# One column buffer widened from 4 to 64 bytes, in an attention and two-layer feed-forward kernel

## The chip, the cores and the metric

The program runs on one core of one Trainium2 chip. The metric is the device time of one execution in microseconds. Before the change it is 1083.17 us, the median of three runs (1083.13, 1083.17 and 1083.59).

A core has five engines with instruction streams of their own: TensorE (PE; its weight loads are listed as PEld), VectorE (DVE), ScalarE (ACT), GpSimd (POOL) and SyncE (SP), which here only issues DMAs. They share an on-chip memory (SBUF) of 128 partitions. A buffer has the same byte address in each partition, and that address is the subject of this case. Matmul results go to a second memory (PSUM).

A matmul has two operands in SBUF. The *stationary* one (at most 128 columns) is loaded by a weight load; the *moving* one (here 512, 256 or fewer columns of 4 bytes) is then streamed past it. The weight load of the next matmul runs beside the stream of the present one.

## The reference

Four batches of eight heads with 576 positions of 64 numbers go through causal softmax attention; a second, linear term reads a memory matrix `M_prev`, and a gate per head mixes both. The result, as 2304 rows of 512, goes through two feed-forward layers, 512 to 2048 to 512 each:

```python
local = softmax(causal(q @ k.T / 8)) @ v
q_p = phi(q)                                   # x + 1 above zero, exp(x) below
mem_out = (q_p @ M_prev) / (q_p @ z_prev + 1e-6)
x = g * mem_out + (1 - g) * local              # g = sigmoid(beta), per head

h = x @ w_in                                   # layer 1
g = where(h >= 1, h, where(h <= -1, 0, (h + 1)**2 / 4))
x = g @ w_out
h = x @ w2_in                                  # layer 2
out = (max(h, 0) + alpha * min(h, 0)) @ w2_out
```

All is float32. The feed-forward layers keep this precision by splitting each operand into a rounded high part and a rest: each product is three matmuls, high by high, high by rest, rest by high.

## The kernel before

**Attention.** Sixteen pairs of heads, in a loop over two pairs at a time (the first and last pairs stand outside the loop). For each pair, PE transposes q, k and phi, makes nine tiles of scores, transposes the probabilities and multiplies by v; DVE takes row minima, sums and scalings; ACT takes the exponentials; POOL prepares phi. Between these, the first-layer weights of tiles 0 to 11 are loaded, rounded by DVE (line 507) and their rest taken by POOL (line 277) into `w_hi` and `w_lo`.

**Feed-forward.** Each layer runs over five blocks of tokens: four of 512 (`NB`) and a last one of 256 (`SHORT`). For each block the 16 tiles `f` of 128 hidden columns follow each other. `hidden` (matmul on line 823) makes one tile of h: four chunks by three products, 12 matmuls with a weight tile stationary and `x_hi` or `x_lo` moving. `project` (line 877) adds the tile's share of the output, three steps of `f` later (`LAG`). Its operands change places with the layer: in layer 1 the weight tile is stationary and `g_hi` or `g_lo` moves, 12 matmuls; in layer 2 `g_hi` or `g_lo` is stationary and the 512 weight columns move, again 12 matmuls, but 6 in the short block, 512 columns wide there too. Between the two, DVE, ACT, DVE, ACT and POOL make `g_hi` and `g_lo` (lines 982 to 992, 929, 935, 952).

```python
def weights(f):
    return (w_hi[:, f], w_lo[:, f]) if f < EARLY else (w_hi_late[:, f - EARLY], w_lo_late[:, f - EARLY])
```

`EARLY` is 12: the weights of tiles 0 to 11 lie in `w_hi` and `w_lo`, those of tiles 12 to 15 in `w_hi_late` and `w_lo_late`. Here they are called *early* and *late*. They are used in the same way and have the same shapes; what differs is where they lie.

**Where buffers lie.** The order of the engines' work is written out by hand with semaphores, and addresses play no part in it. Buffers are placed one after another in the order in which the code names them, each size rounded up to 32 bytes. `xT`, `w_hi`, `w_lo`, `x_hi` and `x_lo` are named ahead of `half_col`, all others after it: `alpha_in`, then all of attention, and, in the same space once attention is done, `part`, `g_raw`, `g_hi`, `g_lo`, `w_hi_late`, `w_lo_late` and `w_stage`. `half_col` holds the constant 0.5 that ACT uses as a bias on line 929.

Of the kernel before, what the change touches and what calls it, by code (L numbers as in the profile page):

```python
# [14 lines left out]
F32 = mybir.dt.float32  # L15
# [6 lines left out]
P = 128  # L22
# [41 lines left out]
def fused_kernel(nc, q, k, v, M_prev, z_prev, beta, w1_in, w1_out, w2_in, w2_out, alpha, out):  # L64
# [10 lines left out]
    with top:  # L75
# [3 lines left out]
        def keep(name, shape, dt):  # L79
            return top.enter_context(nc.sbuf_tensor(name, shape, dt))  # L80
# [4 lines left out]
        w_lo = keep("w_lo", [P, EARLY, WT], F32R)  # L85
        x_hi = keep("x_hi", [P, KC, NB], F32R)
        x_lo = keep("x_lo", [P, KC, NB], F32R)
        half_col = keep("half_col", [P, 1], F32)
        alpha_in = keep("alpha_in", [P, FT], F32)

        w_raw_in = sem("w_raw_in")
# [970 lines left out]
```

## Time and profile before

| | us |
|---|---|
| median of three runs | 1083.17 |
| span of the profiled execution, first to last instruction | 1081.8 |
| PE busy | 1063.8 |
| DVE busy | 504.5 |
| ACT busy | 376.3 |
| POOL busy | 295.9 |
| attention, to the first feed-forward matmul | 272.85 |

The profiled execution is known by its span alone; the median of the runs is 1.4 us above it. Busy times of different engines overlap. A matmul's duration in the trace reaches from its start to its modelled end and is longer than the distance to the start of the next one, as matmuls are pipelined; so two kinds of matmul are compared by the difference of their durations, or by the length of a run of them in the chain of waits, divided by their number.

### The profile page before, as it was taken

To read this page: it belongs to the slowest core of one execution; us is meant where nothing else is said; L and a number is where in the kernel's file an instruction comes from. 1 tells how busy PE (TensorE), PEld (TensorE's weight loads), DVE (VectorE), ACT (ScalarE), POOL (GpSimd) and SP (SyncE) were. 2 spreads that over 40 slices of the span, in tenths; PEclk is the share of its full clock that TensorE was granted. 3 is DMA by queue.
4 is the path that set the end of the run, shared out by engine and by line. 5 is a ranking of instruction groups with operands and counts; after the bars stand their busy time and mean duration, and the time that the engine had idled before them with its cause. 6 is when DMAs were issued, how large, how long until landed. Compare 5 with 4: busy or idle time off the path is not lost.

```text
span 1081.8 us, 16242 instructions
## 1 busy us (share of the span) xinstructions
PE 1063.8 (98%) x5434; PEld 824.8 (76%) x5434; DVE 504.5 (47%) x977; ACT 376.3 (35%) x820; POOL 295.9 (27%) x230
## 2 busy tenths in 40 slices
PE   8999999999999999999999999999999999999998
PEld 5655565555788888888888899888888888888897
DVE  7788888887442322332332256752322322232232
ACT  5776676677422422332232233111211211211121
POOL 4243434431222222132222222322222122122222
PEclk9999999999999999999999999999999999999999
DMA  4333333331120000000000002310100100010010
GB/s 92 70 100 88 91 98 90 80 94 17 39 79 1 1 1 1 0 0 0 0 0 0 0 22 96 98 59 0 39 1 1 39 0 0 0 39 0 0 40 20
DMA packets 88613, 37.75 MB, mean 35 GB/s; under 512 B 63744, under 2 KB 82176, under 8 KB 88576
## 3 DMA queue, kind: packets, MB, share of 16 engines
q1 hardware_dynamic: 88576, 37.25, 12.6%
q8 instruction: 23, 0.38, 0.1%
q14 instruction: 14, 0.11, 0.0%
HBM read 32.52 MB, written 4.72 MB: 34 GB/s over the span
## 4 chain that ended last, share of the span: by engine, by line
PE 90%; DVE 4%; ACT 3%; issue 2%; SPq 0%; DMA 0%; ACTq 0%; DVEq 0%; POOL 0%
PE y L877 37%; PE hid L823 37%; PE score L626 5%; PE turn L639 4%; PE acc L658 3%; ACT prob L312 2%; DVE total_eps L480 2%; PE acc L648 1%; PE score L586 1%; DVE prob L491 1%; PE turn L586 1%; ACT prT L323 1%; PE turn L604 0%; DMA z_in<-in_z_prev 0%; DVE total_inv L485 0%
## 5 line engine op out<-in xcount | busy, mean ns | idle before, releaser
L952 POOL TENSOR_TENSOR g_lo<-g_raw,g_hi 128x512 fp32r<-128x512 f32 (+1 forms) x160 | 193.0, 1206 | 625.7 <-ACT g_hi L935 625.7
L935 ACT ACTIVATE g_hi<-g_raw 128x512 fp32r<-128x512 f32 (+1 forms) x160 | 94.3, 589 | 400.5 <-PE y L877 352.0
L823 PE MATMUL hid<-x_hi,w_hi 128*128 128x512 f32 (+1 forms) x480 | 177.6, 370 | 0.0
L823 PE MATMUL hid<-x_lo,w_hi 128*128 128x512 f32 (+1 forms) x480 | 177.5, 370 | 0.0
L823 PE MATMUL hid<-x_hi,w_lo 128*128 128x512 f32 (+1 forms) x480 | 176.7, 368 | 0.0
L988 DVE TENSOR_SCALAR part<-hid,alpha_in 128x512 f32<-128x512 f32 (+1 forms) x80 | 55.8, 697 | 246.7 <-PE hid L823 246.7
L982 DVE TENSOR_SCALAR part<-hid 128x512 f32<-128x512 f32 (+1 forms) x80 | 51.0, 637 | 191.0 <-PE hid L823 190.3
L929 ACT ACTIVATE part<-part,half_col 128x512 f32<-128x512 f32 (+1 forms) x80 | 54.5, 682 | 161.2 <-DVE part L982 160.9
L823 PEld LDWEIGHTS hid<-x_hi,w_hi 128*128 128x128 f32 x480 | 90.4, 188 | 17.0 <-ACT prob L312 0.2
L823 PEld LDWEIGHTS hid<-x_lo,w_hi 128*128 128x128 f32 x480 | 90.4, 188 | 15.9
L823 PEld LDWEIGHTS hid<-x_hi,w_lo 128*128 128x128 f32 x480 | 90.5, 189 | 15.8
L626 PE MATMUL score<-kphiT,q_diag 128*128 128x64 f32 (+7 forms) x320 | 100.5, 421 | 0.0
L312 ACT ACTIVATE prob<-score,low 128x64 f32<-128x64 f32 (+2 forms) x144 | 76.2, 531 | 58.2 <-DVE low L469 58.0
L877 PE MATMUL y<-g_hi,w_lo 128*128 128x512 f32 (+1 forms) x240 | 89.7, 374 | 0.0
L877 PE MATMUL y<-g_lo,w_hi 128*128 128x512 f32 (+1 forms) x240 | 89.7, 374 | 0.0
L877 PE MATMUL y<-g_hi,w_hi 128*128 128x512 f32 (+1 forms) x240 | 89.4, 373 | 0.0
L877 PE MATMUL y<-w_hi,g_hi 128*128 128x512 f32 x216 | 85.7, 397 | 0.0
L877 PE MATMUL y<-w_lo,g_hi 128*128 128x512 f32 x216 | 85.5, 396 | 0.0
L877 PE MATMUL y<-w_hi,g_lo 128*128 128x512 f32 x216 | 85.5, 396 | 0.0
L985 DVE TENSOR_TENSOR g_raw<-hid,part 128x512 f32<-128x512 f32 (+1 forms) x80 | 51.0, 638 | 66.2 <-ACT part L929 66.2
L491 DVE TENSOR_SCALAR prob<-prob,total_inv,rest 128x64 f32<-128x64 f32 (+2 forms) x144 | 77.1, 583 | 4.0 <-DVE total_inv L485 1.3
L469 DVE TENSOR_REDUCE low<-score 128x1 f32<-128x64 f32 (+2 forms) x144 | 67.4, 485 | 23.6 <-PE score L630 22.7
(100 smaller groups left out, 1698.7 us busy)
## 6 DMA issues: line engine op xcount, KB each, us to landing
w_stage<-in_moe_w_in SPq DMA_DIRECT2D x20, 256.0 KB, 2.7
w_stage<-in_moe_w_out SPq DMA_DIRECT2D x20, 256.0 KB, 3.0
q_in<-in_q SPq DMA_DIRECT2D x32, 128.0 KB, 2.5
k_in<-in_k SPq DMA_DIRECT2D x32, 128.0 KB, 2.4
v_in<-in_v SPq DMA_DIRECT2D x32, 128.0 KB, 2.4
out<-w_stage SPq DMA_DIRECT2D x4, 1024.0 KB, 4.2
w_raw<-in_moe_w_in SPq DMA_DIRECT2D x12, 256.0 KB, 2.7
w_raw<-in_moe_w_out SPq DMA_DIRECT2D x12, 256.0 KB, 2.9
```

What stands on the lines that cost most here:

```text
L312: act.activation(prob[:, PROB_AT[i]:PROB_AT[i] + n], score[:, at:at + n], ACT.Exp, bias=low[:, i:i + 1], scale=-1.0, accum_out=total[:, i: ...
L469: dve.tensor_reduce(low[:, i:i + 1], score[:, at:at + D * (i + 1)], AX.X, ALU.min).then_inc(s_low, 1)
L491: dve.tensor_scalar(tile, tile, total_inv[:, i:i + 1], rest2[:, bass.ds(hp, 1)], ALU.mult, ALU.mult).then_inc(s_scaled, 1)
L626: pe.matmul(score[:, at + lo:at + hi], q_diag[:, i, :], kT[:, lo:hi], start=True, stop=hi < n)
L823: mm = pe.matmul(hid[:, f % RING, 0:size(b)], wgt[:, at], x[:, c, 0:size(b)], start=c == 0 and wgt is hi and x is x_hi, stop=c == KC - 1 a ...
L877: mm = pe.matmul(dst, left, right, start=f == 0 and k == 0, stop=f == FT - 1 and k == 2)
L929: act.activation(part[:, 0:t], part[:, 0:t], ACT.Square, bias=half_col[:, 0:1], scale=0.5).then_inc(s_square[0], 1)
L935: act.activation(g_hi[:, f % G_RING, 0:t], g_raw[:, f % 2, 0:t], ACT.Copy)\
L952: pool.tensor_tensor(g_lo[:, f % G_RING, 0:t], g_raw[:, f % 2, 0:t], g_hi[:, f % G_RING, 0:t].bitcast(F32), ALU.subtract)\
L982: dve.tensor_scalar(part[:, 0:t], h, -1.0, 1.0, ALU.max, ALU.min).then_inc(s_part[0], 1)
L985: dve.tensor_tensor(g_raw[:, f % 2, 0:t], h, part[:, 0:t], ALU.max).then_inc(s_g[0], 1)
L988: dve.tensor_scalar(part[:, 0:t], h, 0.0, alpha_in[:, f:f + 1], ALU.min, ALU.mult)\
```

## The change

`half_col` gets 16 columns of 4 bytes in place of one. Only its first column is read (line 929). Its memset on line 961 writes all of it, so 16 columns instead of one. No instruction is added, removed or moved on any engine.

```diff
         x_lo = keep("x_lo", [P, KC, NB], F32R)
-        half_col = keep("half_col", [P, 1], F32)
+        half_col = keep("half_col", [P, 16], F32)
         alpha_in = keep("alpha_in", [P, FT], F32)
```

With one column the buffer took 32 bytes, with 16 it takes 64, so each buffer behind it moves up by 32 bytes. The addresses in the two built programs (bytes within a partition):

| buffer | before | rest by 64 | rest by 256 | after | rest by 64 | rest by 256 |
|---|---|---|---|---|---|---|
| w_hi | 53376 | 0 | 128 | 53376 | 0 | 128 |
| w_lo | 102528 | 0 | 128 | 102528 | 0 | 128 |
| x_hi | 151680 | 0 | 128 | 151680 | 0 | 128 |
| x_lo | 159872 | 0 | 128 | 159872 | 0 | 128 |
| half_col | 168064 | 0 | 128 | 168064 | 0 | 128 |
| alpha_in | 168096 | 32 | 160 | 168128 | 0 | 192 |
| g_hi | 174304 | 32 | 224 | 174336 | 0 | 0 |
| g_lo | 180448 | 32 | 224 | 180480 | 0 | 0 |
| w_hi_late | 186592 | 32 | 224 | 186624 | 0 | 0 |
| w_lo_late | 202976 | 32 | 224 | 203008 | 0 | 0 |
| w_stage | 219360 | 32 | 224 | 219392 | 0 | 0 |
| q_diag, kphiT, prob, prT0, prT1, v_in, ident | e.g. 192480 | 32 | 224 | e.g. 192512 | 0 | 0 |

Within each of these buffers the pieces that a feed-forward matmul reads start at multiples of 512 bytes, so the rests of the table hold for every one of them. A few columns at the very end (`beta_exp`, `gate`, `rest2`, 16 to 32 bytes each) lie at an odd multiple of 32 after the change and at an even one before.

## Rows read from the trace of the kernel before

**Rows 1.** The page: busy time by engine; granted TensorE clock in 40 slices.

```profile
PE 1063.8 (98%) x5434; PEld 824.8 (76%) x5434; DVE 504.5 (47%) x977; ACT 376.3 (35%) x820; POOL 295.9 (27%) x230
...
PEclk9999999999999999999999999999999999999999
```

**Rows 2.** Busy time by stretch: attention, layer 1, layer 2; clock, DMA share, GB/s.

```profile
0.00:272.85 272.85, 258.68 (x1658) 158.39 (x1658) 228.94 (x575) 189.76 (x512) 102.97 (x70) 1.00 0.33 81
272.85:716.76 443.91, 443.91 (x2121) 368.48 (x2122) 165.10 (x239) 128.31 (x214) 108.62 (x88) 1.00 0.07 24
716.76:1075.00 358.24, 358.24 (x1645) 295.84 (x1644) 110.44 (x164) 57.13 (x92) 84.13 (x72) 1.00 0.03 13
```

**Rows 3.** Groups by line and shape, PE: out<-moving,stationary; count | busy us, mean ns.

```profile
L823 PE MATMUL hid<-x_hi,w_hi 128*128 128x512 f32 x384 | 150.5, 392 | 0.0
...
L823 PE MATMUL hid<-x_hi,w_lo 128*128 128x512 f32 x384 | 149.6, 389 | 0.0
L877 PE MATMUL y<-w_hi,g_hi 128*128 128x512 f32 x216 | 85.7, 397 | 0.0
...
L877 PE MATMUL y<-g_hi,w_lo 128*128 128x512 f32 x192 | 76.2, 397 | 0.0
...
L823 PE MATMUL hid<-x_hi,w_hi_late 128*128 128x512 f32 x128 | 50.7, 396 | 0.0
...
L877 PE MATMUL y<-w_hi_late,g_hi 128*128 128x512 f32 x72 | 28.0, 389 | 0.0
...
L823 PE MATMUL hid<-x_hi,w_hi 128*128 128x256 f32 x96 | 27.1, 282 | 0.0
...
L877 PE MATMUL y<-g_hi,w_hi_late 128*128 128x512 f32 x64 | 24.9, 389 | 0.0
...
L823 PE MATMUL hid<-x_hi,w_hi_late 128*128 128x256 f32 x32 | 9.0, 281 | 0.0
```

**Rows 4.** Chain of waits in the layers: start us, us, piece with its matmuls.

```profile
507.46 2.76 PE hid L823 x12
510.22 2.81 PE y L877 x12
...
532.66 10.89 PE y L877 x48
...
905.25 2.81 PE y L877 x12
908.05 2.73 PE hid L823 x12
...
913.59 2.81 PE hid L823 x12
```

**Rows 5.** Groups by line and shape, DVE: count | busy us, mean ns | idle before.

```profile
L969 DVE CAST w_hi<-w_stage 128x1024 fp32r<-128x1024 f32 x12 | 8.2, 683 | 0.0
...
L969 DVE CAST w_hi_late<-w_stage 128x1024 fp32r<-128x1024 f32 x8 | 5.5, 682 | 0.0
...
L420 DVE MEMSET prob<- 128x64 f32 x5 | 0.4, 112 | 0.1
...
L961 DVE MEMSET half_col<- 128x1 f32 x1 | 0.1, 59 | 0.0
```

**Rows 6.** Groups by line and shape, POOL.

```profile
L952 POOL TENSOR_TENSOR g_lo<-g_raw,g_hi 128x512 fp32r<-128x512 f32 x128 | 169.3, 1323 | 551.8 <-ACT g_hi L935 551.8
L257 POOL TENSOR_SCALAR expneg<-q_in 128x640 f32<-128x640 f32 x15 | 29.3, 1951 | 0.0
L277 POOL TENSOR_TENSOR w_lo<-w_raw,w_hi 128x1024 f32 x12 | 28.2, 2351 | 50.5 <-DVE w_hi L507 50.5
...
L952 POOL TENSOR_TENSOR g_lo<-g_raw,g_hi 128x256 fp32r<-128x256 f32 x32 | 23.6, 738 | 73.9 <-ACT g_hi L935 73.9
```

**Rows 7.** DVE's first guard of the row sums, in attention.

```profile
L480 DVE TENSOR_SCALAR total_eps<-total 128x4 f32<-128x4 f32 x16 | 17.6, 1101 | 3.1 <-ACT prob L312 2.4
```

**Rows 8.** Chain of waits in one pair of attention.

```profile
78.59 1.41 DVE total_eps L480
```

## The prediction

> **What bounds the kernel now.** I read the busy times and the clock of the page first. PE is busy for 1063.8 us of the span of 1081.8, and the granted clock stands at the top, 2.4 GHz, in every slice [rows 1]. The view by stretch shows where: in the two layers, from 272.85 to 1075.00 us, PE is busy for all of 443.91 + 358.24 = 802.15 us, while DVE, ACT and POOL are busy for less than 40% of either stretch [rows 2]. In attention PE is busy for 258.68 of 272.85 us, with DVE at 84%. So in the layers every nanosecond by which a matmul gets longer or shorter reaches the end, and an instruction of another engine reaches it only by growing several times over. The change moves no instruction. What it can alter is the time of instructions whose operands move by 32 bytes, so the third view is the list of groups by shape, to see if instructions that are the same but for their addresses take different times.
>
> They do. Take the 512-column matmuls of the layers and note where the two operands lie, by the rests by 64 in the table of addresses [rows 3]:
> - `hid` with early weights: both at 0. 392 and 389 ns in the rows shown, 391 in the third, 1152 of them.
> - `hid` with late weights: moving 0, stationary 32. 396 ns in the row shown, the first of three of 395 to 397, 384 of them.
> - `y` of layer 1 with early weights: moving 32, stationary 0. 397 ns in the row shown, one of three of 396 to 397, 576 of them.
> - `y` of layer 2 with early weights: moving 0, stationary 32. 397 ns in the row shown, one of three of 396 to 397, 648 of them.
> - `y` with late weights, either layer: both at 32. 389 ns in both rows shown, of six of 389 to 390, 192 and 216 of them.
>
> Late weights are slower than early ones in `hid` and faster in `y`, with the same shape, the same code and the same clock. So it is not the late buffer, nor the offset of 32 as such: the long time comes where the two operands have different rests, the short one where they agree. The chain of waits gives the same in distances between starts, without the modelled ends [rows 4]: 12 mismatched ones take 2.81 us (234.2 ns each), 48 matched ones with both at 32 take 10.89 us (226.9 each), 12 matched ones with both at 0 take 2.73 us in layer 2 (227.5 each) and 2.76 in layer 1 (230.0 each), the last right behind mismatched ones. The gap of 7.3 ns between 234.2 and 226.9 is the gap of 396 or 397 to 389.
>
> **The change part by part.** After it every operand of every matmul of the layers has the rest 0 by 64.
>
> *Mismatched matmuls become matched.* Against the 389.3 ns of the matched late ones (389, 389 and 390 in each layer): 648 of `y` in layer 2 at 396.3 lose 7.0 ns each, 4.5 us; 576 of `y` in layer 1 at 396.7 lose 7.4 each, 4.3 us; 384 of `hid` at 396.0 lose 6.7 each, 2.6 us. Together 1608 matmuls and 11.4 us.
>
> *Matched matmuls in between.* The early ones of `hid` average 390.7, 1.4 above the floor, times 1152 is 1.6 us. I put this down to the first few behind a switch, since the pieces in layer 1 take 2.76 us and those in layer 2 take 2.73 [rows 4]. If the switches are what costs, it goes as well; if it is the price of rest 0, it stays and is then paid by the late ones too (0.6 ns by 2.73 against 12 times 226.9; for all 3168 matmuls that is 1.9 us at most). I take half of the gain, 0.8 us, with 0 and 1.6 as its ends and 1.9 us of loss as a further bound.
>
> *256-column matmuls.* 282 ns matched and 281 mismatched [rows 3]: no gain; 1 ns on 576 of them is 0.6 us either way.
>
> *Attention.* All its operands of PE move together, from rest 32 to rest 0. Matched at 32 was as fast as matched at 0, so I take nothing. DVE and ACT: the rounding of weights on DVE takes 683 ns with its destination at 0 and 682 with it at 32, the source at 32 in both [rows 5], so a rest of 32 costs DVE nothing. POOL never has all three operands at 0 in this trace. With two of three at 0 it takes 2351 ns for 1024 columns; from the two sizes with all at 32 (1323 for 512, 738 for 256, so 2.29 ns a column and 153 fixed) I would get 2493, 6% more [rows 6]. So the bounds for POOL are nothing and 6% off, and 6% of its 102.97 us in attention [rows 2] is 6.2 us, of which the chain takes little, as it runs over PE, DVE and ACT. I take 0, with 1 us as the end of the range of gain, and as much of a loss.
>
> *The memset.* 16 columns for one. One column takes 59 ns and 64 columns 112 [rows 5], so it costs at most 0.05 us more, on DVE just behind the last work of attention, and the first matmuls of layer 1 run beside it. Nothing; if that cover were gone, 0.05 us.
>
> *Feeding PE.* A step of `f` becomes 0.08 to 0.16 us shorter out of about 5.6 (24 matmuls). DVE has 63% and POOL 76% of layer 1 idle [rows 2], and the lag is three steps, so nothing becomes late.
>
> The sum is 11.4 + 0.8 = 12.2 us. Against the profiled execution: 1081.8 - 12.2 = 1069.6 of span. The median of the runs is 1.4 us above that span, taken as constant, which makes 1071.0 us. About 0.2%, 2 us, is what a measurement of this kernel can tell from no change.
>
> A rule of the Trainium skill speaks against this. "TensorE: Matmul & The Clock Gate", under "Step-by-step: what each phase is for", gives PE two independent read ports into SBUF, one for the stream and one for weight loads. By that rule the two operands have no way to meet, and their relative address is worth nothing. The rows show 7 ns between matmuls that differ in relative address alone; by the rule the sum would be 0 and the time 1083.2.
>
> **The rivals.**
>
> *A. The clash depends on higher address bits, and stays.* What the trace shows is fast at a difference of 0 and slow at 96 (224 against 128, by the rests by 256). After the change the three mismatched kinds have 0 against 128, a difference the trace does not contain. It is fast if only the rest by 64 or 128 counts. If the rest by 256 counts, all three kinds stay at 396 or 397, and the time at 1083.2. For it: nothing in the rows has tested that difference. Against it: pieces within a buffer start at different multiples of 512 from each other and still give 226.9 over whole runs of 48, so what counts is finer than 512, and most such groupings are finer than 256.
>
> *B. The clash shrinks but does not go.* The same difference of 128 could cost half of the 7 ns: a gain of 5.7 us, 1077.5.
>
> *C. Slower: the new difference clashes harder.* Same place, same 1608 matmuls. At a difference of half of 256 the two streams could meet at twice the price, 14 ns over the floor, which adds another 11.4 us: 1094.6. It decides as soon as those rows stand above 397. For it speaks only that 128 is farther from 0 than 96; against it the same as against A.
>
> *D. Attention gains too.* In each pair DVE's addition to four columns of sums takes 1101 ns on average [rows 7], and it lies on the chain with 1.41 us [rows 8]. It stands still beside a POOL operation of 1951 ns [rows 6], which I take for its cause. If POOL gets 15% faster at rest 0, 0.3 us of that go in each of 15 pairs, 4.4 us: 1066.6. For it: POOL was never seen with all at 0, and 6% is hinted at. Against: DVE shows nothing.
>
> *E. Addresses have no part in the 7 ns.* Then all rows of PE stay, and the time at 1083.2. For it: the traces compare different places of the program, and early and late weights are used at different times in a block. Against: `hid` gets slower with late weights and `y` faster, in both layers, and I find no other property that changes sides in this way. The Trainium skill would have it so: "SBUF — State Buffer", under "Specifications (TRN2)", gives the memory 16-byte lines and a penalty for each step to a new one, and an offset of 32 and one of 0 both start a line. The DVE rows agree with that rule, the PE rows do not.
>
> *F. The widening changes nothing in the placement.* The addresses of the built program exclude it.
>
> **How the numbers follow.** The forecast has 0.70: the mechanism stands on three comparisons of early and late (`hid`, `y` of layer 1, `y` of layer 2), all in agreement, and all that is left is whether 128 counts as equal. Its own range is 1071.0 with 1.4 below (1.6 - 0.8 of switches, 0.6 of short matmuls) and 2.7 above (0.8 that is not gained and the 1.9 us of loss), so 1069.6 to 1073.7. A has 0.08, B 0.09, C 0.04, D 0.06, E 0.03, F nothing. The range should leave out no more than 0.2: leaving out A, C and E (0.15) it reaches from D, 1066.6, to the far side of B, 1079. Faster by over 0.2% is the forecast, B and D, less a little: 0.84. Within 0.2% are A and E with the remainder: 0.12. Slower is C: 0.04.
>
> **What would show it.** In the groups by shape, all 512-column rows of `hid` and `y` at 389 to 391. In the chain, 12 `y` in 2.73 us instead of 2.81, and a layer 2 that ends about 6 us sooner after its start (4.5 of `y`, 1.3 of `hid`, and its share of the switches), layer 1 likewise, with attention at 272.9 within 1. Rows still at 396 mean A or E, at 392 or 393 B, above 398 C. A first feed-forward matmul at 270 or less means D. The forecast is wrong if the rows of `y` with early weights do not fall to within 2 ns of those with late ones.

## The result: 1080.9 us, a gain of 0.2% where 1.1% was forecast

| | before | after |
|---|---|---|
| median, us | 1083.18 | 1080.89 |
| lowest to highest, 12 runs each | 1083.09 to 1083.68 | 1080.80 to 1081.83 |
| ratio | | 0.9979 (95% interval 0.9972 to 0.9986) |
| span of the profiled execution, us | 1081.8 | 1079.4 |

The kernel is faster by 2.3 us. The forecast was 12.2 us, with a range from 1066.6 to 1079.0. The measured time lies outside the range.

The page of the changed kernel: span and busy time.

```profile
span 1079.4 us, 16242 instructions
...
PE 1060.6 (98%) x5434; PEld 823.8 (76%) x5434; DVE 504.5 (47%) x977; ACT 376.0 (35%) x820; POOL 295.5 (27%) x230
```

PE's busy time fell by 3.2 us [rows 1], and that of the other engines by 0.4 us at most. The groups by shape of the changed kernel (out<-moving,stationary; count | busy us, mean ns | idle before) answer to [rows 3]:

```profile
L823 PE MATMUL hid<-x_hi,w_hi 128*128 128x512 f32 x384 | 150.5, 392 | 0.0
...
L877 PE MATMUL y<-w_hi,g_hi 128*128 128x512 f32 x216 | 85.3, 395 | 0.0
...
L877 PE MATMUL y<-g_hi,w_lo 128*128 128x512 f32 x192 | 75.8, 395 | 0.0
...
L823 PE MATMUL hid<-x_hi,w_hi_late 128*128 128x512 f32 x128 | 50.5, 395 | 0.0
...
L877 PE MATMUL y<-w_hi_late,g_hi 128*128 128x512 f32 x72 | 28.0, 389 | 0.0
```

The three slow kinds still stand apart: they fell from 396 or 397 ns to 394 or 395, and did not reach the 389 of the kinds that were fast. By the means of their three rows each, 648 at 394.7, 576 at 394.3 and 384 at 394.7 save 1.1 + 1.3 + 0.5 us; `y` with late weights gives back 0.1. By these figures, rounded to a nanosecond, that is about 2.9 us; the span fell by 2.4 us.

The chain of waits of the changed kernel: start us, us, piece.

```profile
272.83 2.95 PE hid L823 x12
```
```profile
495.09 2.73 PE hid L823 x12
497.83 2.79 PE y L877 x12
...
531.25 10.90 PE y L877 x48
```
```profile
872.62 2.76 PE hid L823 x12
875.37 2.80 PE y L877 x12
```

The layers begin at 272.83 us, as before (272.85, [rows 2]), so all of the gain is in them. Twelve `y` went from 2.81 us [rows 4] to 2.79 and 2.80. Twelve matched `hid` went from 2.76 to 2.73 in layer 1 and from 2.73 to 2.76 in layer 2, a trade that comes to nothing.

DVE and POOL, groups by shape of the changed kernel, with all operands at rest 0 by 64:

```profile
L969 DVE CAST w_hi_late<-w_stage 128x1024 fp32r<-128x1024 f32 x8 | 5.5, 684 | 0.0
L961 DVE MEMSET half_col<- 128x16 f32 x1 | 0.1, 72 | 0.0
```
```profile
L257 POOL TENSOR_SCALAR expneg<-q_in 128x640 f32<-128x640 f32 x15 | 29.3, 1952 | 0.0
L277 POOL TENSOR_TENSOR w_lo<-w_raw,w_hi 128x1024 f32 x12 | 28.3, 2356 | 50.5 <-DVE w_hi L507 50.5
```

Against 682, 1951 and 2351 [rows 5, 6] neither engine got faster; the differences are 1 to 5 ns, all upwards. The wider memset cost 13 ns beside other work.

### The profile page after: what moved, and what is told of

Its sections match the earlier page's. It is cut to its first block, busy times and chain, and to the rows that moved or that the text cites. A ratio compares the mean times of both kernels' runs of the same rounds, so it can differ in the third digit from the quotient of the medians.

```text
span 1079.4 us, 16242 instructions
## 1 busy us (share of the span) xinstructions
PE 1060.6 (98%) x5434; PEld 823.8 (76%) x5434; DVE 504.5 (47%) x977; ACT 376.0 (35%) x820; POOL 295.5 (27%) x230
## 4 chain that ended last, share of the span: by engine, by line
PE 90%; DVE 4%; ACT 3%; issue 2%; SPq 0%; DMA 0%; ACTq 0%; DVEq 0%; POOL 0%
PE y L877 37%; PE hid L823 37%; PE score L626 5%; PE turn L639 4%; PE acc L658 3%; ACT prob L312 2%; DVE total_eps L480 2%; PE acc L648 1%; PE score L586 1%; DVE prob L491 1%; PE turn L586 1%; ACT prT L323 1%; PE turn L604 0%; DMA z_in<-in_z_prev 0%; DVE total_inv L485 0%
```

## The experiments

Below, D is the difference between the rests by 256 of a matmul's moving operand and its weights. It was 96 before for the three slow kinds and 0 for the fast ones, and it is 128 after. It is counted modulo 256, and both signs occur in each kernel: where `g` is the moving operand of a slow kind it lies above the weights, and in the other two slow kinds the stationary operand lies above. All kernels start from the one before (`half_col` of one column) unless the text says otherwise. Each was timed against it on the same chip. Remarks behind # in the diffs are this text's own.

| kernel | D of the slow kinds | us | ratio to before, 95% interval |
|---|---|---|---|
| d0 | 0 (also by 512) | 1069.83 | 0.9877 (0.9861 to 0.9894) |
| d256 | 0 (256 by 512) | 1069.73 | 0.9876 (0.9859 to 0.9892) |
| half48 | 0, attention moved too | 1069.95 | 0.9876 (0.9859 to 0.9892) |
| d16 | 16 | 1075.35 | 0.9926 (0.9910 to 0.9943) |
| d32 | 32 | 1081.39 | 0.9984 (0.9974 to 0.9994) |
| d64 | 64 | 1080.87 | 0.9977 (0.9967 to 0.9986) |
| first32 | 96, everything moved by 32 | 1083.06 | 0.9999 (0.9990 to 1.0009) |
| ffn_only | 128, attention not moved | 1081.14 | 0.9980 (0.9971 to 0.9990) |
| g_only | 0 for `g`, 96 for late weights | 1076.04 | 0.9932 (0.9916 to 0.9949) |
| x_lo_only | 0, but `x_lo` at 96 | 1079.84 | 0.9968 (0.9956 to 0.9981) |
| w_lo_only | 0, but `w_lo` at 96 | 1082.65 | 0.9993 (0.9983 to 1.0002) |
| att_k | 0 in the layers, 96 in attention's scores | 1070.19 | 0.9876 (0.9860 to 0.9893) |

### d0 and d256: take the difference away

```diff
+            pad = sb("pad", [P, 104])      # d0: 416 bytes; d256: [P, 40], 160 bytes
             part = sb("part", [P, NB])
```

Expected of d0:

> half_col is one column as before; 416 bytes of padding stand ahead of part, so g_hi, g_lo and the late weights have the same rest by 512 (128) as x_hi, x_lo and the early weights. Attention is as before. Theory R (the price depends on the difference D between the starts of the moving operand and of the weights loaded beside it; here D is 0 for every matmul): the rows of y with early weights and of hid with late weights fall from 396-397 to 389-390 ns, 12 y take 2.73 us, and the time is 1083.2 - 12 = 1071 us (1069.5 to 1072.5). Theory N (the price belongs to these places of the program, not to addresses): rows stay at 394 to 397, time 1081 to 1083.

Expected of d256:

> As d0 with 160 bytes of padding: D is 256 bytes by the rest by 512, and 0 by the rest by 256. Theory R256 (only D modulo 256 counts): as d0, 389-390 ns and 1071 us. Theory R512 (D counts modulo 512 or more): rows of y with early weights stay between 392 and 397, time 1076 to 1083. Theory N: 1081 to 1083.

They gave 13.3 and 13.4 us. The groups of d0 by shape:

```profile
L878 PE MATMUL y<-w_hi,g_hi 128*128 128x512 f32 x216 | 84.2, 390 | 0.0
...
L878 PE MATMUL y<-g_hi,w_lo 128*128 128x512 f32 x192 | 74.7, 389 | 0.0
L824 PE MATMUL hid<-x_hi,w_hi_late 128*128 128x512 f32 x128 | 49.8, 389 | 0.0
```

The chain of d256, in layer 2:

```profile
872.17 2.72 PE y L878 x12
874.89 2.72 PE hid L824 x12
877.61 2.72 PE y L878 x12
```

All kinds now stand at 389 or 390, and a step of 24 matmuls takes 5.44 us where it took 5.54. The gain is larger than the 11.4 us of the mismatched kinds: the matched `hid` in between came down as well, from 390.7 to 389.3. Theory R256 holds: with equal rests by 256, a difference of 256 by 512 costs nothing. The gain lies in addresses alone, as attention and all instructions are those of before.

### first32: is it the difference or the place?

```diff
+        pad_first = keep("pad_first", [P, 8], F32)
         xT = keep("xT", [P, KC, T], F32)
```

> half_col is one column as before; 32 bytes of padding stand ahead of xT, so that every buffer moves up by 32 bytes: the early ones have the rest 160 by 256 and the others 0. D is 96 as before. Theory R (only differences count): every row within 0.7 ns of before (396-397 mismatched, 389 matched) and 1083.2 us within 0.5. Theory S (each operand pays for its own address, and the early buffers were the good ones at a rest of 128): the early operands lose their place, rows change by 2 ns or more, and the time leaves 1083.2 by more than 2 us.

Its groups by shape:

```profile
L824 PE MATMUL hid<-x_hi,w_hi 128*128 128x512 f32 x384 | 150.5, 392 | 0.0
...
L878 PE MATMUL y<-w_hi,g_hi 128*128 128x512 f32 x216 | 85.7, 397 | 0.0
...
L878 PE MATMUL y<-w_hi_late,g_hi 128*128 128x512 f32 x72 | 28.0, 389 | 0.0
```

These are the rows of before [rows 3] to the nanosecond, with `g` and the late weights at the addresses that they have in the changed kernel. So a shift of all buffers by 32 bytes is worth nothing: the time follows the difference, which is still 96, and not the place.

### d32, d64 and ffn_only: how the price depends on the difference

```diff
+            pad = sb("pad", [P, 112])      # d32: 448 bytes; d64: [P, 120]; ffn_only: [P, 8]
             part = sb("part", [P, NB])
```

> As d0 with 448 bytes of padding: D is 32 bytes. If the price is paid for any difference, the mismatched rows stand at 393 to 397 ns and the time at 1078 to 1083. If it is paid only for differences near half a period and falls off towards 0, they stand at 390 to 392 and the time is 1072 to 1076. Theory N: 1081 to 1083.

> As d32 with 480 bytes of padding ahead of part: D is 64 bytes. D = 32, 96 and 128 cost 5.9 to 7.3 ns on a mismatched matmul and left the time at 1080.9 to 1083.2. Theory R256 (0 is the only cheap difference of a period of 256): mismatched rows 394 to 397 ns, time 1080 to 1084. A theory by which whole units of 64 bytes are cheap, as the prediction had it in part: 389-391 ns and 1070 to 1073.

> half_col is one column as before; 32 bytes of padding ahead of part move the buffers of the layers alone, to where the changed kernel has them (D = 128); attention stays where it was. If all of the gain is in the layers, the rows are those of the changed kernel (394-395 mismatched, 389-390 with late weights) and the time is 1080.9 within 0.4. If attention gave the gain, 1083.2.

d32, by shape:

```profile
L878 PE MATMUL y<-g_hi,w_hi 128*128 128x512 f32 x192 | 76.0, 396 | 0.0
```

d64, by shape:

```profile
L878 PE MATMUL y<-w_hi,g_hi 128*128 128x512 f32 x216 | 85.5, 396 | 0.0
L878 PE MATMUL y<-g_lo,w_hi 128*128 128x512 f32 x192 | 75.2, 392 | 0.0
...
L824 PE MATMUL hid<-x_hi,w_hi_late 128*128 128x256 f32 x32 | 8.9, 278 | 0.0
```

D = 32 and D = 64 cost nearly as much as 96 and 128. A full step of 64 bytes is no cheaper, which was the belief behind the forecast. The expectation for d64 missed one kind: `y` of layer 1, where the moving operand lies 64 above the weights, averages 393.3 in its three rows (395, 393, 392), while `y` of layer 2, with the roles changed, is at 395 to 396. So the sign counts a little. The 256-column matmuls behave otherwise: in d64 the mismatched ones of `hid` take 277 to 278 ns, where d0 has them at 282 to 283, so a difference does not slow them, and here it even shortened them. ffn_only has the rows of the changed kernel (one of them 1 ns off) and its time within 0.3 us: attention has no share in the 2.3 us that these runs can tell.

### d16: half a step

```diff
+            pad = sb("pad", [P, 40])
             part = sb("part", [P, NB])
...
-            g_hi = sb("g_hi", [P, G_RING, NB], F32R)
+            g_hi = sb("g_hi", [P, G_RING * NB + 64], F32R)[:, 4:4 + G_RING * NB].rearrange("p (r n) -> p r n", r=G_RING)
```

(`g_lo`, `w_hi_late` and `w_lo_late` likewise.)

> As d256, but the contents of g_hi, g_lo and the late weights start 16 bytes into their buffers: D is 16 bytes, half of the smallest step tried so far. If two operands share a unit of 32 bytes or more that alone counts, 389 ns and 1070 us; if any difference of whole 16-byte lines costs, 393 to 397 ns and 1078 to 1084.

By shape:

```profile
L878 PE MATMUL y<-w_hi,g_lo 128*128 128x512 f32 x216 | 84.2, 390 | 0.0
...
L878 PE MATMUL y<-g_lo,w_hi 128*128 128x512 f32 x192 | 75.7, 394 | 0.0
...
L824 PE MATMUL hid<-x_lo,w_hi_late 128*128 128x512 f32 x128 | 50.0, 391 | 0.0
...
L878 PE MATMUL y<-w_lo_late,g_hi 128*128 128x512 f32 x72 | 28.2, 391 | 0.0
```

Neither expectation held; 1075.35 lies between them. In `y` of layer 2 the stationary operand (`g`) starts 16 bytes past a multiple of 32 and the moving one on it: 389 to 390, almost free. In `hid` with late weights, where the operands lie alike, the 391 is a mean of 392 in layer 1, behind the slower `y`, and 389 in layer 2. With the moving operand 16 above (`y` of layer 1) the matmul is at 394. The last row has D = 0, both operands at 16 past a multiple of 32, and pays 2 ns. So below 32 bytes the place counts after all, for the moving operand at least, and its content should start at a multiple of 32 as well.

### g_only: move one partner

```diff
+            pad = sb("pad", [P, 104])
             part = sb("part", [P, NB])
...
+            pad_late = sb("pad_late", [P, 24])
             w_hi_late = sb("w_hi_late", [P, FT - EARLY, WT], F32R)
```

> As d0, but with 96 bytes of padding ahead of w_hi_late: g_hi and g_lo have D = 0 against the early weights, the late weights stay at 96 against everything else. Theory R (the pair decides): y with early weights 389-390 ns in both layers, hid with late weights 396 (384 matmuls), and y with late weights, 389 in all kernels so far, rises to 396 (408 matmuls); time 1069.8 + 792 x 7 ns = 1075.3, up to 1077 with the switches between kinds. Theory L (the place of g alone decides): y fast throughout, hid with late weights 396: 1072.5.

By shape:

```profile
L879 PE MATMUL y<-g_hi,w_hi 128*128 128x512 f32 x192 | 74.8, 389 | 0.0
...
L825 PE MATMUL hid<-x_hi,w_lo_late 128*128 128x512 f32 x128 | 50.7, 396 | 0.0
...
L879 PE MATMUL y<-w_lo_late,g_hi 128*128 128x512 f32 x72 | 28.7, 398 | 0.0
```

`y` with late weights, at 389 to 391 in every other kernel, rises once its partner has moved away: in layer 1 to 396 to 397 (three rows), in layer 2 to 393 to 398. The time of 1076.04 fits 1075.3 to 1077. It is the pair that counts.

### w_lo_only and x_lo_only: one matmul in three

```diff
+        pad_w = keep("pad_w", [P, 24], F32)    # 96 bytes
         w_lo = keep("w_lo", [P, EARLY, WT], F32R)
+        pad_x = keep("pad_x", [P, 40], F32)    # 160 bytes
         x_hi = keep("x_hi", [P, KC, NB], F32R)
```

In x_lo_only the same two paddings stand around `x_lo`. In both, 160 bytes stand ahead of `part`.

> As d0 by the rest by 256, but w_lo alone lies 96 bytes off (a padding of 96 ahead of it and of 160 behind it). In hid each chunk runs the weights w_hi, w_hi, w_lo. Theory own (a matmul pays for the difference to its own weights): the third of each three stands at 234 ns from start to start, in the groups x_hi,w_lo at 396 and the two with w_hi at 389. Theory next (it pays for the weights that are loaded beside it, those of the next matmul): the second of each three is slow, in the groups x_lo,w_hi at 396 and the other two at 389. The same holds in y of layer 1 (g_lo,w_hi slow by next; g_hi,w_lo by own). Time for 384 + 192 + 216 matmuls of 7 ns: 1069.8 + 5.5 = 1075.3 by both.

> As d0 by the rest by 256, but x_lo alone lies 96 bytes off; of each three matmuls of hid, early and late, the second streams x_lo. w_lo_only had made all three of hid slow (394 to 396) where one in three was mismatched. Theory pair (each mismatched matmul pays for itself): 389 for the rows with x_hi, 396 for x_lo,w_hi; 512 x 7 ns, 1073.4 us. Theory lag (a disturbed stream takes several matmuls to fall back into the fast rhythm, so one in three keeps all slow): all rows of hid at 393 to 396 and 1069.8 + 1536 x 5.5 ns = 1078.2, y at 389 to 391.

w_lo_only, `hid` with early weights by shape:

```profile
L826 PE MATMUL hid<-x_hi,w_hi 128*128 128x512 f32 x384 | 151.9, 396 | 0.0
L826 PE MATMUL hid<-x_hi,w_lo 128*128 128x512 f32 x384 | 151.4, 394 | 0.0
L826 PE MATMUL hid<-x_lo,w_hi 128*128 128x512 f32 x384 | 151.2, 394 | 0.0
```

Both theories of the first fell: not one of three is slow but all are, and the time was 1082.65 instead of 1075.3. Its rows alone do not say whether the price belongs to a matmul's own weights or to the next one's; the end of this section does. x_lo_only was made for the question that this left, and theory pair (1073.4) fell there too: 1079.84, where lag said 1078.2. The timeline of x_lo_only shows the lag itself, in 12 `y` of layer 2, all of them matched, behind a piece of `hid` with mismatches. Columns: start us, us:

```profile
880.54 0.40 PE L880 MATMUL y<-w_hi,g_hi 128*128 128x512 f32 x1
...
882.39 0.39 PE L880 MATMUL y<-w_lo,g_hi 128*128 128x512 f32 x1
...
883.30 0.39 PE L826 MATMUL hid<-x_hi,w_hi 128*128 128x512 f32 x1
```

From 880.54 to 882.39 eight matmuls go at 231 ns each, from there to 883.30 four at 227 or 228. Here a disturbed stream takes some eight matmuls to settle, though nothing in them is mismatched. Lag was right in kind and off in size at two places. Of the early rows of `hid`, the one of x_hi,w_lo stood at 391 instead of 393 to 396; all rows of `hid` together took 6.3 us more than in d0, where lag had 8.4. The early rows of `y` stood at 388 to 394 instead of 389 to 391, which is another 3.3 us.

**Own weights or the next one's?** The trace of the kernel before has a place that tells the two apart. At the end of a block of layer 2, `y` with late weights (both operands at the rest 224 by 256) is followed by `hid` with early weights (both at 128). Each matmul there agrees with its own weights. The only pair that is 96 apart is the stream of the last `y` and the weights that are loaded beside it, those of the first `hid`. In d0 all of these lie at 128. Start us, us, before and then d0:

```profile
766.52 0.40 PE L877 MATMUL y<-w_lo_late,g_hi 128*128 128x512 f32 x1
766.76 0.39 PE L823 MATMUL hid<-x_hi,w_hi 128*128 128x512 f32 x1
...
768.84 0.39 PE L823 MATMUL hid<-x_hi,w_hi 128*128 128x512 f32 x1
...
770.20 0.39 PE L823 MATMUL hid<-x_hi,w_hi 128*128 128x512 f32 x1
```
```profile
844.61 0.39 PE L878 MATMUL y<-w_lo_late,g_hi 128*128 128x512 f32 x1
...
846.88 0.39 PE L824 MATMUL hid<-x_hi,w_hi 128*128 128x512 f32 x1
```

In the kernel before, the first step takes 0.24 us, the ten steps up to 768.84 take 232 ns each, and the next six 227. In d0 the same ten take 227 each. One load beside a stream with another rest thus cost 0.05 us, spread over ten starts. By theory own this place costs nothing, so the price belongs to the weights loaded beside the stream, the next matmul's (shown at D = 96; in d32 the first step is 0.24 us as well). Within a run of one kind, w_lo_only apart, both weights have the same rest, so the D of the table is the same by either reading. It is also the price of a switch between two matched kinds, on which the prediction put the slower `hid` in between.

### att_k: the same difference in attention

```diff
+            pad_k = sb("pad_k", [P, 24])       # 96 bytes
             kphiT = sb("kphiT", [P, 2, S])
...
+            pad_p = sb("pad_p", [P, 40])       # 160 bytes
             prob = sb("prob", [P, PROB_AT[QT]])
...
+            pad = sb("pad", [P, 40])           # as in d256
             part = sb("part", [P, NB])
```

> The layers as in d256 (D = 0). In attention kphiT alone lies 96 bytes off: it is the moving operand of the score matmuls (stationary q_diag) and of those with m_in. There a matmul of 512 columns takes two passes, 430 ns from start to start, over twice the 213 of its columns at 2.4 GHz and close to none over. If attention pays like the layers, the score row of 512 columns rises from 594 ns by 7 to 14 and the time by up to 3 us over 1069.8; if a weight load there has room enough, nothing changes by more than 0.5 us.

att_k, scores by shape:

```profile
L628 PE MATMUL score<-kphiT,q_diag 128*128 128x512 f32 x64 | 32.8, 594 | 0.0
...
L628 PE MATMUL score<-kphiT,q_diag 128*128 128x192 f32 x32 | 8.2, 339 | 0.0
...
L628 PE MATMUL score<-kphiT,q_diag 128*128 128x128 f32 x32 | 7.4, 313 | 0.0
```

d256, the same:

```profile
L626 PE MATMUL score<-kphiT,q_diag 128*128 128x512 f32 x64 | 32.8, 594 | 0.0
...
L626 PE MATMUL score<-kphiT,q_diag 128*128 128x192 f32 x32 | 7.9, 330 | 0.0
...
L626 PE MATMUL score<-kphiT,q_diag 128*128 128x128 f32 x32 | 7.1, 302 | 0.0
```

The long one, for which a rise was named, does not move. The ones of 192 and 128 columns do, by 9 and 11 ns, on 64 matmuls: 0.6 us. The time is 0.5 us above d256, within what these runs can tell. Being short is not enough for it: the 192-column matmuls of `kphiT` with `m_in`, moved against each other as well, stay at 326 ns. Why some rise and others do not is open. That a matmul of 512 columns takes two passes there is an inference from 430 being about twice 213; no run tests it.

### half48: the change with the right number

```diff
-        half_col = keep("half_col", [P, 1], F32)
+        half_col = keep("half_col", [P, 48], F32)
```

> The change with another number: half_col gets 48 columns (192 bytes) in place of 16, no other padding. All later buffers, those of attention too, then have the rest 128 by 256 like the early ones, D = 0 everywhere. Theory R256: 1069.7 us, as d256, if attention does not care where it lies; up to 1 us off if it does. Theory N is out.

1069.95 us, 1.2% faster than the kernel before, and 1.0% under the changed kernel's median of 1080.89. Widening to 192 bytes instead of 64 brings what the forecast ascribed to 64 and about 1 us more, for the larger part because the price of the switches goes in full. Attention, moved by 160 bytes, takes no notice beyond 0.2 us.

## Why the prediction was wrong

- *What bounds the kernel, and that nanoseconds of PE reach the end.* Right. In d0 the rows of matmuls lose about 13 us (11.4 in the slow kinds, 1.5 in `hid` with early weights), and the time 13.3.
- *The slow kinds are those whose two operands lie differently.* Right. In d0 the difference goes and the slow kinds become fast; in g_only one partner moves and the fast kind becomes slow. Both rule out rival E. first32, where all move and nothing changes, rules out that the place of each operand by itself is what costs, but by itself it would fit E too. One thing the reading left out: what counts is the weights loaded beside the stream, which are the next matmul's. In runs of one kind that is the same.
- *"After it every operand of every matmul of the layers has the rest 0 by 64", and so "mismatched matmuls become matched".* This is the step that failed, and with it the term of 11.4 us. The reading named the operands by their rests by 64 and called equal rests matched. But in the trace of before, the matched ones had equal rests by 256 too (128 and 128, or 224 and 224). The rows could not tell the two rules apart, and the change separates them: it puts 0 beside 128. d64 and ffn_only show that differences of 64 and 128 still cost most of the price, and d256 that 256 is free. With d32 and the kernel before, and with both signs of each, every multiple of 32 between 0 and 256 was tried, and all of them cost. The term of 11.4 us measured 2.9 us by the rows.
- *Rival A* was this very mechanism, with 0.08. Its argument against ("most such groupings are finer than 256") rested on no row. Its price was a little off: at D = 128 the slow kinds stand at 394 to 395, where A had 396 to 397 and B 392 or 393, and 1080.9 lies between the 1083.2 of A and the 1077.5 of B. The sum of 0.17 for both was too little for a difference that no row had tested.
- *Matched matmuls in between.* The price of switches was the right reading, as the place at 766.52 us in the trace of the kernel before shows, and its size was about right as well: in d0 these rows are at 389 to 390, 1.5 us less, where the prediction had 1.6 if all of it goes. In the changed kernel the switches are still there and the rows still average 390.7, so nothing came of the 0.8 us in the sum.
- *256-column matmuls at nothing.* Right: 281 to 283 ns in the changed kernel, against 280 to 283.
- *Attention, DVE, POOL and the memset at nothing.* Right: the layers start within 0.02 us of before, and ffn_only equals the changed kernel. The hint of 6% on POOL was false; with all three operands at rest 0, its subtraction takes 2356 ns against 2351. Rival D falls with it.
- *The rule of two read ports* in the Trainium skill ("TensorE: Matmul & The Clock Gate", "Step-by-step: what each phase is for") gave 1083.2. Its number is nearer than the forecast, but its reason is not borne out: by it, d0 could not have gained 13.3 us, and the load at 766.52 us could not have slowed the stream beside it. The 16-byte lines of the Trainium skill's page "SBUF — State Buffer" ("Specifications (TRN2)") would make all these kernels alike too. DVE's rows agree with that (682 to 684 ns), PE's do not.

## What to carry to other kernels

Where matmuls run back to back with new weights for each, compare the start addresses of the moving operand and of the weights loaded beside it by their rests by 256: equal rests were worth 3% of a 512-column matmul here, and each of the differences 32, 64, 96 and 128 lost most of it or all. Alignment of each buffer by itself is no goal, and a buffer of one column in the middle of the list can shift everything behind it. Before crediting a rule to a trace, list which other rules the same rows satisfy, and look up which of them the change keeps.

## What the runs showed of the hardware

- A 512-column matmul with its own weight load starts every 227 ns at D = 0 (12 in 2.72 us) and, at differences of 32 to 128 bytes, mostly every 232 to 234 ns (12 in 2.79 to 2.81 us in the chains of before and after; 392 to 397 ns instead of 389 in the groups by shape), at the same granted clock of 1.0 (2.4 GHz). 256-column ones show no gain from D = 0: 282 to 283 ns in d0, 277 to 283 mismatched.
- The price is not paid by the mismatched matmul alone: with one mismatched in three all three are slow (394 to 396 ns in w_lo_only, 391 to 396 in x_lo_only), and so are the next eight to ten starts behind it, though all match.
- The clash is between a stream and the weight load beside it, the next matmul's: one such load at D = 96, between matmuls that agree with their own weights, cost 0.05 us over ten starts. The cause inside the chip is open: the runs fix a period of 256 bytes and the sign's small part, and say nothing of why.
